# An mLSTM mixer with two expert layers: exponents' rows sent directly, weight pieces later, new orders on four engines

## The diff under test

The second half of batch 0's exponents is loaded from SBUF as the first is, by SP and ACT, and no longer from DRAM; the copy to DRAM comes after it. SP fetches `w_in` piece i three tiles later, and ACT and POOL split it later, the last one after all tiles. On PE the scores come ahead of x's transposes and the keys' transposes ahead of the gate matmuls, and the product with the values waits for the halves of PW one by one. ACT takes W before the copies of kT and qT, one half each, and the output gate behind them. POOL masks W before it scales the keys, which also waits for x of the tile before the last. DVE chooses routing keys at other chunks. Behind the mixer PE waits for 2 weight pieces where it waited for 8 (PI).

```diff
@@ -185,7 +185,7 @@
 
         LOADS = 2 * 16
         EXPONENTS = 4 * 16
-        FIRST_EXPONENTS = 6 * 16
+        FIRST_EXPONENTS = 6 * 16, 8 * 16
 
         HALVES = [slice(par * DP, (par + 1) * DP) for par in range(2)]
 
@@ -225,17 +225,17 @@
         def three_beside(g, u):
             return u == RING - 1 and g >= RING
 
-        def first_columns(eng, j, done):
+        def first_columns(eng, half, j, done):
             for par in range(2):
                 row = par * DP + j * NP
-                eng.dma_start(exp_l[0][row:row + NP, :].bitcast(F32),
-                              parts[par:H:2, 2 + j, 0:SPAN].bitcast(F32)).then_inc(done, 16)
-
-        def first_rows(eng, j):
+                eng.dma_start(exp_l[half][row:row + NP, :].bitcast(F32),
+                              parts[par:H:2, 2 + j, half * SPAN:(half + 1) * SPAN].bitcast(F32)).then_inc(done, 16)
+
+        def first_rows(eng, half, j):
             for par in range(2):
                 row = par * DP + H + j
-                eng.dma_start(exp_r[0][row:row + 1, :, :].bitcast(F32),
-                              parts[par:H:2, j, 0:SPAN].bitcast(F32)).then_inc(exp_in[0], 16)
+                eng.dma_start(exp_r[half][row:row + 1, :, :].bitcast(F32),
+                              parts[par:H:2, j, half * SPAN:(half + 1) * SPAN].bitcast(F32)).then_inc(exp_in[half], 16)
 
         @block.sync
         def _(sp):
@@ -273,9 +273,9 @@
             load_rows(0, 1, 1)
             sp.wait_ge(exp_const, 2)
             sp.wait_ge(parts_hi, 1)
-            first_rows(sp, 0)
+            first_rows(sp, 0, 0)
             sp.wait_ge(parts_hi, 2)
-            first_columns(sp, 0, exp_in[0])
+            first_columns(sp, 0, 0, exp_in[0])
             load_out_gates(0, 1, 1)
             sp.wait_ge(values_zero, 3)
             load_values(0, 1, 1)
@@ -287,9 +287,6 @@
                     sp.wait_ge(pieces.ok, i)
                 pieces.fetch_up(sp, 0, lambda r, c: w_in[r, c], i)
 
-            weights(0)
-            sp.wait_ge(rows_step, ALL_ROWS)
-            sp.dma_start(part_rows.rearrange("j r t -> r j t"), parts[:].bitcast(F32)).then_inc(parts_out, 16)
 
             def next_rows(g):
 
@@ -316,8 +313,16 @@
                     next_rows(g)
                 if g == 0:
                     sp.wait_ge(exp_const, 4)
+                    sp.wait_ge(parts_hi, 3)
+                    first_rows(sp, 1, 0)
+                    sp.wait_ge(parts_hi, 4)
+                    first_columns(sp, 1, 0, exp_in[1])
+                    sp.wait_ge(rows_step, ALL_ROWS)
+                    first_columns(sp, 1, 1, exp_in[1])
+                    sp.dma_start(part_rows.rearrange("j r t -> r j t"), parts[:].bitcast(F32)).then_inc(parts_out, 16)
+                elif g == RING - 1:
                     sp.wait_ge(parts_out, 16)
-                    load_exponents(0, 1)
+                    next_exponents(g)
                 elif g % RING == RING - 1 and g // RING + 2 < G // RING:
                     next_exponents(g)
                 if g > 1:
@@ -325,7 +330,8 @@
                 if 0 < g <= G - RING:
                     next_values(g - 1)
                 if g % RING == 0 and g > 0:
-                    weights(g // RING)
+                    weights(g // RING - 1)
+            weights(G // RING - 1)
             for g in range(G - 2, G):
                 finished(g)
             for u in range(RING):
@@ -362,44 +368,56 @@
                 nc.gpsimd.memset(xt[u][:, DM:3 * P], 0.0).then_inc(pads_ok, 1)
             pool.wait_ge(exp_const, 2)
             pool.wait_ge(rows_step, C_LO)
-            first_columns(pool, 1, columns_in)
+            first_columns(pool, 0, 1, columns_in)
             pool.wait_ge(wg_zero, 1)
             for n, (a, w) in enumerate(XK):
                 nc.gpsimd.dma_start(wg[0:w, n, 0:E], w_gate[a:a + w, :]).then_inc(wg_in, 16)
 
             pool.wait_ge(cols_step, 3)
 
+            def split(i):
+                pool.wait_ge(pieces.hi_ok, i + 1)
+                pieces.split_lo(True, i, 0, W_in).then_inc(pieces.ok, 1)
+
+            def scaled_keys(b, c):
+
+                g, u, i = tile_of(b, c)
+                pool.wait_ge(tile_in[u], (i + 1) * LOADS)
+                old = before_it(b, c, RING)
+                pool.wait_ge(kw_free, RING + (states_through(*old) if old else 0))
+                nc.gpsimd.tensor_tensor(kw[u][:, :, 0:D], k_in[u][:, :, 0:D],
+                                        spread(eZ, g, H, D), ALU.mult).then_inc(kw_ok, 1)
+
             def body(b, c):
 
                 g, u, i = tile_of(b, c)
                 if own_half(b, c):
                     pool.wait_ge(cols_step, 6)
-                if c < NCH - 1:
-                    pool.wait_ge(tile_in[u], (i + 1) * LOADS)
-                    old = before_it(b, c, RING)
-                    pool.wait_ge(kw_free, RING + (states_through(*old) if old else 0))
-                    nc.gpsimd.tensor_tensor(kw[u][:, :, 0:D], k_in[u][:, :, 0:D],
-                                            spread(eZ, g, H, D), ALU.mult).then_inc(kw_ok, 1)
-
+                if c < NCH - 1 and g < 2:
+                    scaled_keys(b, c)
                 for par in range(2):
                     pool.wait_ge(w_ok, g * 2 + par + 1)
                     pool.sem_inc(pool_turn_mixer)
                     nc.gpsimd.affine_select(out=W[u][:, par], in_=W[u][:, par], compare_op=ALU.is_ge, fill=0.0, base=0,
                                             pattern=[[0, NP], [1, P]], channel_multiplier=-1).then_inc(masked_ok, 1)
+                if c < NCH - 1 and g >= 2:
+                    pool.wait_ge(y_ok, g - 1)
+                    scaled_keys(b, c)
                 if 0 < c < NCH - 1:
                     pool.wait_ge(c_ok, states_through(b, c - 1))
                     nc.gpsimd.tensor_tensor(C_kept[:, :, :, :].rearrange("p n r d -> p n (r d)"),
                                             C[:, :, :, :].rearrange("p n r d -> p n (r d)"),
                                             spread(carry, g, NP, 2 * VP), ALU.mult).then_inc(kept_ok, 1)
-                if u == RING - 1:
-
-                    pool.wait_ge(pieces.hi_ok, i + 1)
-                    pieces.split_lo(True, i, 0, W_in).then_inc(pieces.ok, 1)
+                if three_beside(g, u) and g > 2 * RING:
+                    split(i - 1)
+                if g == 2 * RING:
+                    split(0)
                 if b == 0 and c == 2:
                     tables.early_by_gpsimd()
 
             tiles(pool, body)
             tables.by_gpsimd(pool)
+            split(G // RING - 1)
 
         @block.vector
         def _(dve):
@@ -518,6 +536,9 @@
                 dve.wait_ge(lg_pe, g - (G - RING) + 1)
                 nc.vector.tensor_copy(L[:, bass.ds(g, 1), :].rearrange("p o e -> p (o e)"), pL[:, 0:E]).then_inc(lg_ok, 1)
 
+            def keys_of(b):
+                return bass.ds(b * NCH, NCH), NCH, b * KEY_STEPS
+
             def body(b, c):
                 g, u, i = tile_of(b, c)
                 last = before_it(b, c, 1)
@@ -536,19 +557,18 @@
                     finish(*last)
                 if b == 0 and c == 0:
                     low_parts(1)
-                if b == 0:
-                    if c == 4:
-                        tables.early_by_vector(dve)
-                    return
-                whole, at = bass.ds(b * NCH - NCH, NCH), b * KEY_STEPS - KEY_STEPS
-                if c == 2:
+                if b == 0 and c == 4:
+                    tables.early_by_vector(dve)
+                if b > 0 and c == 2:
                     dve.wait_ge(tables.early, 4)
                     dve.wait_ge(lg_ok, b * NCH)
-                    tables.choose_start(dve, whole, NCH, at)
-                elif c == 3:
-                    tables.choose_keys(dve, whole, NCH, at)
-                elif c == 4:
-                    tables.first_compare(dve, tables.ramp1[:, :], whole, NCH, at)
+                    tables.choose_start(dve, *keys_of(b - 1))
+                if b > 0 and c == (5 if b < B - 1 else 3):
+                    tables.choose_keys(dve, *keys_of(b - 1))
+                if b > 1 and c == 0:
+                    tables.first_compare(dve, tables.ramp1[:, :], *keys_of(b - 2))
+                if b == B - 1 and c == 4:
+                    tables.first_compare(dve, tables.ramp1[:, :], *keys_of(b - 1))
 
 
             dve.wait_ge(cols_step, 3)
@@ -617,9 +637,13 @@
             high_parts(0)
             column_constants(1)
             act.wait_ge(rows_step, A_LO)
-            first_rows(act, 1)
+            first_rows(act, 0, 1)
             out_gate(0, 0, 0)
             by_token(0)
+
+            def split(i):
+                act.wait_ge(pieces.stage_in[0], i * UPS + UPS)
+                pieces.split_hi(True, i, 0, W_in).then_inc(pieces.hi_ok, 1)
 
             def transposed(g, u):
 
@@ -629,36 +653,48 @@
```

(58 more changed lines are left out.)

## What the kernel has to compute

```python
def _attn_ref(q, k, v, i_gate, f_gate, o_gate):      # B, H, S, D = 4, 8, 768, 40
    ...
    for t in range(S):
        m_new = np.maximum(f_gate[:, :, t] + m, i_gate[:, :, t])
        f_stab = np.exp(f_gate[:, :, t] + m - m_new)
        i_stab = np.exp(i_gate[:, :, t] - m_new)
        m = m_new
        C = f_stab[:, :, None, None] * C + i_stab[:, :, None, None] * np.einsum('bhd,bhe->bhde', vt, kt)
        n = f_stab[:, :, None] * n + i_stab[:, :, None] * kt
        h_tilde = np.einsum('bhde,bhe->bhd', C, qt)
        denom = np.maximum(np.abs(np.einsum('bhd,bhd->bh', n, qt)[:, :, None]), 1.0)
        y[:, :, t] = (1.0 / (1.0 + np.exp(-o_gate[:, :, t]))) * h_tilde / denom
# x = y as (3072, 320)
# first MoE (8 experts, d_ff 1024): tokens to experts by the sorted logits x @ w_gate,
#   with a capacity of 384 each; out = relu(x @ w1[e]) @ w2[e]
# then elu(x @ w_in) @ w_out, d_ff 2048
```

## Baseline

| | |
|---|---|
| median of 3 runs | 795.14 us (793.32 to 795.95) |
| profiled execution, own time | 794.11 us |
| its span | 792.4 us |
| busy over the span | PE 96%, DVE 66%, ACT 59%, POOL 50% |
| mixer, busy in 20 us from 40 / 60 / 80 us: PE | 18.84 / 18.60 / 18.33 us |
| the same, DVE | 15.73 / 18.18 / 16.13 us |
| the same, ACT | 12.82 / 12.24 / 12.76 us |
| granted clock of PE, 0 to 20 / 20 to 40 / 40 to 60 us | 1.00 / 0.83 / 1.00 |
| mean busy share of the 16 DMA engines, 20 to 120 us | 1.01 to 1.07 in each 20 us |
| one weight piece, ACT (L1045, L1046), at 23.63 us | 0.64 and 0.54 us |
| the same piece, POOL (L1053, L1056), at 25.42 us | 1.26 and 0.72 us |

### Its profile

How to read it: one execution, slowest core, us unless ns; L and a number is a source line. 1 busy time by engine, 2 the same in 40 slices (tenths; PEclk the granted TensorE clock), 3 DMA queues, 4 the chain that set the end, 5 groups by cost and what they waited for, 6 DMA issues and landing times.

```text
span 792.4 us, 18425 instructions
## 1 busy us (share of the span) xinstructions
PE 761.1 (96%) x6783; PEld 699.6 (88%) x6783; DVE 523.2 (66%) x1430; ACT 470.1 (59%) x1010; POOL 393.7 (50%) x468
## 2 busy tenths in 40 slices
PE   9899999999999999999999999999999999999995
PEld 8777777778789898999999899989999999999894
DVE  8679898778687678647765866586577656441431
ACT  7466665324277628763884588277728853892673
POOL 7456656544227525660655176336525660773233
PEclk9899999999999999999999999999999999999998
DMA  9999999144103121211221122202121111221000
GB/s 126 174 196 192 181 174 177 60 127 125 56 26 89 51 72 43 65 55 51 62 61 62 35 67 65 73 26 64 51 72 50 57 59 48 72 58 36 1 1 25
DMA packets 137777, 61.17 MB, mean 77 GB/s; under 512 B 104472, under 2 KB 135960, under 8 KB 137688
## 3 DMA queue, kind: packets, MB, share of 16 engines
q1 hardware_dynamic: 113368, 48.66, 26.5%
q0 software_dynamic: 2464, 7.89, 3.1%
q10 hardware_dynamic: 21856, 3.45, 3.0%
HBM read 51.67 MB, written 8.26 MB: 76 GB/s over the span
## 4 chain that ended last, share of the span: by engine, by line
PE 66%; ACT 6%; DVE 4%; issue 2%; POOL 1%; DMA 1%; ACTq 0%; SPq 0%; POOLq 0%
PE bank L1968 7%; PE bank L2063 7%; PE bank L1969 7%; PE bank L1975 7%; PE bank L2065 6%; PE bank L2064 6%; PE bank L1977 3%; PE bank L1976 3%; PE bank L2021 3%; PE bank L2023 3%; PE bank L2022 3%; PE bank L1901 2%; PE bank L2009 2%; PE bank L2006 1%; ACT unit L1821 1%
## 5 line engine op out<-in xcount | busy, mean ns | idle before, releaser
L1360 POOL TENSOR_TENSOR gl_lo<-unit,gl_hi 128x384 fp32r<-128x384 f32 x128 | 130.4, 1019 | 267.3 <-ACT gl_hi L1837 267.2
L2063 PE MATMUL bank<-Wo_hi,gl_hi 128*128 128x320 f32 x384 | 124.7, 325 | 0.6 <-POOL gl_lo L1360 0.6
L2065 PE MATMUL bank<-Wo_hi,gl_lo 128*128 128x320 f32 x384 | 118.6, 309 | 0.0
L2064 PE MATMUL bank<-Wo_lo,gl_hi 128*128 128x320 f32 x384 | 118.4, 308 | 0.0
L1801 ACT ACTIVATE hid_hi<-bank 128x384 fp32r<-128x384 f32 x64 | 31.4, 491 | 129.7 <-PE bank L1977 129.7
L1635 DVE SCALAR_TENSOR_TENSOR unit<-bank,unit 128x384 f32<-128x384 f32 x104 | 57.8, 556 | 73.7 <-ACT bank L1830 73.7
L1818 ACT ACTIVATE unit<-bank 128x384 f32<-128x384 f32 x128 | 62.2, 486 | 49.2 <-PE bank L1977 39.9
L1968 PE MATMUL bank<-x_hi,Wi_hi 128*128 128x384 f32 x224 | 80.2, 358 | 2.4 <-DVE unit L1638 1.6
L1969 PE MATMUL bank<-x_hi,Wi_lo 128*128 128x384 f32 x224 | 75.7, 338 | 0.0
L2063 PEld LDWEIGHTS bank<-Wo_hi,gl_hi 128*128 128x128 f32 x384 | 72.5, 189 | 3.1 <-POOL gl_lo L1360 3.1
L1638 DVE TENSOR_TENSOR unit<-unit,bank 128x384 f32<-128x384 f32 x128 | 70.9, 554 | 4.4
(11 more groups left out here) (303 smaller groups left out, 2044.7 us busy)
## 6 DMA issues: line engine op xcount, KB each, us to landing
stage<-in_moe_w_dram SPq DMA_DIRECT2D x32, 320.0 KB, 2.9
stage<-in_moe_w_dram SPq DMA_DIRECT2D x32, 256.0 KB, 2.6
stage<-in_moe_w_dram SPq DMA_DIRECT2D x96, 64.0 KB, 2.4
k_in<-in_k_dram SPq DMA_DIRECT2D x24, 160.0 KB, 4.4
q_in<-in_q_dram SPq DMA_DIRECT2D x24, 160.0 KB, 4.7
v_in<-in_v_dram SPq DMA_DIRECT2D x24, 160.0 KB, 4.1
x_rows<-xt SPq DMA_DIRECT2D x24, 160.0 KB, 3.6
o_in<-in_o_gate_dram ACTq DMA_DIRECT2D x21, 160.0 KB, 4.3
```

The lines of the kernel that those rows point to most:

```text
L1360: nc.gpsimd.tensor_tensor(gl_lo[:, b, :], ex[:, b, :], gl_hi[:, b, :].bitcast(F32), ALU.subtract).then_inc(gl_ok, 1)
L2063: nc.tensor.matmul(acc[j][:, 0:DM], gl_hi[:, f % RG, t_], Wo_hi[:, f, :], start=(f == 0), stop=False)
L2064: nc.tensor.matmul(acc[j][:, 0:DM], gl_hi[:, f % RG, t_], Wo_lo[:, f, :], start=False, stop=False)
L2065: return nc.tensor.matmul(acc[j][:, 0:DM], gl_lo[:, f % RG, t_], Wo_hi[:, f, :], start=False, stop=(f == NF2 - 1))
```

## On the chip

Change in run time: +0.69%.

| | before | after |
|---|---|---|
| median | 794.66 us | 800.64 us |
| profiled execution, own time | 794.11 us | 800.9 us |
| its span | 792.4 us | 799.2 us |
| scores of chunk 8 begin | 61.13 us | 55.87 us |
| scores of chunk 10 begin | 72.20 us | 75.96 us |

The changed kernel is slower: its time is 1.0069 times that of the kernel before, with a 95% interval of 1.0055 to 1.0083, about 6 us.

A forecast was written before the change was run, and what follows sets the result against it. TensorE's order of work was taken to set the mixer's pace, PE busy nine tenths of it. Terms -5 (start), -4 (steady tiles) and +2 (tail) gave -7 us, so 788.1 us, range 783.5 to 792.5.

The forecast's parts named there:

- the start: At chunk 3, PE waits 2.76 us for exponents through DRAM; loading them straight from SBUF should give back about 5 us.
- the steady tiles: Twenty tiles, 35.10 to 142.18 us: scores ahead overlap the transposes' wait for xt, gaining 4 of 6 us.
- the tail: At the mixer's end, the last weight piece, split after ScalarE's last xT copy, costs about 1.5 us, perhaps 2.
- all phases behind moving along: Behind the mixer, the phases should move along rigidly, with no separate gain or loss counted.
- The clock: At chunk 3, matmuls behind the wait run longer, granted clock 0.83; most of the 5.85 us excess hangs on the wait.
- The way to slower: In 21 mixer tiles, waiting 0.4 us each for rows or xT costs 8 us: about 796 us or more; slower 0.06.
- the later key scaling: In the mixer's tiles, key scaling comes later and delays the loads while 16 DMA engines are already busy; no separate size.

## Looking back

### Why the prediction was wrong

The forecast was 788.1 us from three terms, -5 for the start, -4 for the steady tiles, +2 for the tail, with all phases behind moving along. The measured time is 800.64 us.

**The start: right in size, wrong in what followed.** The forecast took the wait for chunk 3's exponents and the half clock behind it as 5 us to be had. The trace shows 6.3 us at chunk 3, and 5.3 us are left at chunk 8. The step that failed is that this gain would be kept to the end: the sum let everything behind the start move along with it, and put the tiles' waits for loads at nothing. The main cause of the measured outcome is this: the tiles were ahead, the loads were not. From 30 to 66 us SP's DMAs were issued back to back, with 1.7 us of waits for other engines in 36, so a weight piece landed at about 61.3 us in both kernels. In the changed one ScalarE stood for 6.26 us until it was there, with the xT copy (x's transposes out of PSUM, which free the place for PE's next ones) behind it in its order. So PE stood for 4.22 us and then ran at a granted clock of 0.50 for 12.5 us. Chunks 8 to 10 took 20.09 us instead of 11.07, +9.0 us against the 5.3 us gained. With the exponents sent through DRAM again and all else as changed, chunk 8 was back at 60.52 us, the piece was waited for 0.73 us, and the kernel took 796.4 us, 1.0008 times the kernel before. So the direct rows, which start the tiles earlier, made this kernel slower by about 4 us.

The Trainium skill, "DMA: Bandwidth & Descriptors", section "Issuing engines are not separate DMA queues", says that DMAs of all issuers end on the same 16 DMA engines and interleave. The trace agrees as far as it goes: the mean busy share of the 16 was 0.95 to 1.07 in every 20 us from 20 to 140 in the changed kernel, at 161 to 199 GB/s, with the loads of two issuers in it.

**It was ScalarE's order, then the loads themselves.** With only piece 1 split later, the wait went on to piece 2 (4.81 us) and the kernel took 798.45 us. With pieces 1 to 5 split later the half clock was gone and the time was 795.82 us, but TensorE's weight loads waited for rows of q and v 11 times, 7.5 us in all, and its matmuls 3.4 us. With pieces 1 to 6 hardly loaded at all the time was 790.85 us, though one split still waited 3.54 us and PE 1.11 us behind it. Of the kernels measured, only that with fewer bytes to load kept the gain of the start. Fetching the pieces earlier instead did not help: 797.96 us, with the waits moved to chunks 4 to 6.

**The clock.** The forecast read the clock's part in the start rightly from the rows of before, and did not ask what a new wait would cost. The 4.22 us wait cost 9.0 us, about twice its length. The Trainium skill, "TensorE: Matmul & The Clock Gate", section "HAM oscillation — how this bites in real kernels", warns that waits for DMA put TensorE back on the lower level; the trace agrees, with 0.50 behind the wait of 4.22 us, which hung on the DMA of piece 1.

**The steady tiles: -4 us forecast, 0 measured.** The forecast had x's transposes wait for VectorE's xt with the scores behind them, 5.9 us in 100, and took 4 us as gained over 20 tiles. That wait did go. But chunks 10 to 23 took 69.95 us against 69.98. With pieces 1 to 6 hardly loaded the same chunks took 68.71 us, so some 1.2 us of a gain was eaten by waits around the pieces: the steps into chunks 20 and 23 took 6.4 us in the changed kernel and 5.9 without those loads. With the transposes put ahead of the scores again (and piece 1 split later) nine steps took 1.1 us more. From chunk 10 to 16, ahead of these waits, six steps of the changed kernel took 31.38 us against 32.19 before. So PE's order alone is worth some 0.12 us a step and the whole change 0.14, somewhat over half of the 0.2 forecast. Part of the rest is in the chunks with gates: the step into them took 5.90 us, where it mostly took 5.67 before, and the others 4.8 to 5.1. Why they take longer was not isolated.

**The tail: +2 us forecast, 2.5 measured.** The forecast had the last weight piece, split behind the last xT copy, hold up the next phase. That is right: with no piece split behind the tiles the end took 1.8 us less, which is that term. The other 0.7 us lie ahead of the last xT copy and were not forecast; their cause is open.

**The way to slower** that the forecast named was 0.4 us of waiting in every tile. It had the busy DMA engines right as the ground, and missed that the wait gathers in one place and is doubled by the clock. Its other ground, the later key scaling, can be seen but was not tested: from 24 to 145 us SP waited 7.7 us for it where it had waited 1.7, but up to 66 us only 1.1 where it had been 0.9, so it can have had little part in the long wait. A chance of 0.06 for slower was too small: the share of 1.01 to 1.07 was in the profile, and a start that is 5 us ahead with full queues behind it was the case to work out.

### What to carry to other kernels

Before counting an early gain through to the end, look whether the loads of the next tiles can move with it: a load queue that waits for nobody keeps its times, and every consumer that comes earlier only waits longer. An engine that does side work in order with the main chain must not ask for a load that may be late; put such work behind the chain's own step, at a distance that still holds when the tiles get faster. A wait of TensorE is to be priced with the slow clock that may follow: here 4.22 us of it cost 9.0.

### What the runs showed of the hardware

The time for which TensorE stood does not alone tell whether the clock falls, as far as one trace of each kernel shows. Behind waits of 4.22, 3.10 and 2.91 us stretches with 0.50, 0.59 and 0.61 followed. With the exponents through DRAM a wait of 2.16 us was followed by matmuls of 0.80 us that take 0.50 elsewhere, and 20 to 40 us had 0.83. With the pieces early PE stood for 2.4 us up to 49.75, and 40 to 60 us had a granted clock of 1.00.

In the stretch from 30 to 66 us of the changed kernel 27131 of 28905 packets were under 512 B, and the 16 DMA engines moved 177 GB/s in it while nearly always busy; in the kernel before it was 184 GB/s. For this mix of small packets that is what the loads got in either order of the tiles.
